# Splitting three of fourteen q/k loads into fp32r parts for the score matmuls

**Profile.** One profiled execution on the slowest core, in us unless ns is written; L12 is line 12 of the kernel. 1 busy time (PEld: TensorE's weight loads), 2 busy tenths in 40 slices (PEclk: granted clock), 3 DMA queues, 4 the chain that ended last, 5 costly groups with the idle time before them and its releaser, 6 DMA issues.

```text
span 1096.4 us, 13519 instructions
## 1 busy us (share of the span) xinstructions
PE 1085.1 (99%) x4888; PEld 911.6 (83%) x4888; DVE 636.6 (58%) x937; ACT 573.4 (52%) x875; POOL 40.3 (4%) x26
## 2 busy tenths in 40 slices
PE   8999999999999999999999999999999999999997
PEld 7878888888888888888888888888888888889897
DVE  6755665556556555555555665655655655555554
ACT  6665755545555454554554554554545555455543
POOL 0150510000000000000000000000000000000000
PEclk9999999999999999999999999999999999999999
DMA  9923000000000000000000000000000000000000
GB/s 350 292 77 96 1 1 20 20 0 19 19 0 19 7 12 8 11 19 0 19 19 0 19 19 0 19 19 0 19 19 0 14 0 19 1 1 20 1 17 18
DMA packets 59351, 33.33 MB, mean 30 GB/s; under 512 B 50369, under 2 KB 54977, under 8 KB 59073
## 3 DMA queue, kind: packets, MB, share of 16 engines
q1 hardware_dynamic: 59328, 33.04, 10.7%
HBM read 26.87 MB, written 6.16 MB: 30 GB/s over the span
## 4 chain that ended last, share of the span: by engine, by line
PE 98%; DMA 1%; DVE 0%; ACT 0%; SPq 0%; DVEq 0%; issue 0%
PE y_acc L447 16%; PE hid L427 16%; PE hid L431 16%; PE y_acc L441 16%; PE hid L429 16%; PE y_acc L443 16%; PE y_acc L390 4%; PE fold_acc L416 1%; DMA qk<-k_dram 1%; SPq L287 0%; ACT w_in_hi L541 0%; DVEq L114 0%; DVE y L699 0%; SPq L288 0%; DVE neg_max L703 0%
## 5 line engine op out<-in xcount | busy, mean ns | idle before, releaser
L758 DVE TENSOR_TENSOR gated_lo<-gated,gated_hi 128x512 fp32r<-128x512 f32 (+1 forms) x384 | 265.9, 692 | 267.6 <-ACT gated_hi L600 267.6
L600 ACT ACTIVATE gated_hi<-gated 128x512 fp32r<-128x512 f32 (+1 forms) x384 | 239.3, 623 | 290.9 <-DVE gated L750 145.9
L447 PE MATMUL y_acc<-gated_lo,w_out_hi 128*128 128x512 f32 (+1 forms) x768 | 295.4, 385 | 0.0
L443 PE MATMUL y_acc<-gated_hi,w_out_hi 128*128 128x512 f32 (+1 forms) x768 | 295.3, 385 | 0.0
L441 PE MATMUL y_acc<-gated_hi,w_out_lo 128*128 128x512 f32 (+1 forms) x768 | 295.2, 384 | 0.0
L595 ACT ACTIVATE ramp<-hid,zero 128x512 f32<-128x512 f32 (+1 forms) x192 | 130.7, 681 | 104.8 <-PE hid L431 102.6
L595 ACT ACTIVATE ramp<-hid,half 128x512 f32<-128x512 f32 (+1 forms) x192 | 130.4, 679 | 97.0 <-PE hid L431 94.7
L753 DVE SCALAR_TENSOR_TENSOR gated<-ramp,hid 128x512 f32<-128x512 f32 (+1 forms) x192 | 129.8, 676 | 87.7 <-ACT ramp L595 86.6
L750 DVE TENSOR_TENSOR gated<-ramp,hid 128x512 f32<-128x512 f32 (+1 forms) x192 | 130.0, 677 | 78.1 <-ACT ramp L595 76.8
L447 PEld LDWEIGHTS y_acc<-gated_lo,w_out_hi 128*128 128x128 f32 x768 | 144.2, 188 | 27.7 <-DVE gated_lo L758 0.3
L443 PEld LDWEIGHTS y_acc<-gated_hi,w_out_hi 128*128 128x128 f32 x768 | 144.2, 188 | 27.4
(11 more groups left out here) (75 smaller groups left out, 548.9 us busy)
## 6 DMA issues: line engine op xcount, KB each, us to landing
v_raw<-v_dram SPq DMA_DIRECT2D x44, 128.0 KB, 2.9
out_dram<-out_sb SPq DMA_DIRECT2D x44, 128.0 KB, 2.4
qk<-q_dram SPq DMA_DIRECT2D x10, 512.0 KB, 11.3
qk<-k_dram SPq DMA_DIRECT2D x10, 512.0 KB, 12.6
raw_a<-w_in_dram SPq DMA_DIRECT2D x4, 512.0 KB, 5.9
raw_b<-w_out_dram SPq DMA_DIRECT2D x1, 2048.0 KB, 14.2
raw_b<-w_in_dram SPq DMA_DIRECT2D x1, 2048.0 KB, 7.6
raw_a<-w_out_dram SPq DMA_DIRECT2D x1, 2048.0 KB, 8.8
```

Source lines behind the costliest of these rows:

```text
L443: nc.tensor.matmul(acc[:, m, 0:n], w_hi[:, f, cols], gated_hi[:, r, 0:n], start=False, stop=False)
L447: mm = nc.tensor.matmul(acc[:, m, 0:n], w_hi[:, f, cols], gated_lo[:, r, 0:n], start=False, stop=(f == NF - 1))
L600: nc.scalar.activation(gated_hi[:, f % GATE_RING, 0:n], gated[:, f % 2, 0:n], ACT.Copy) \
L758: nc.vector.tensor_tensor(gated_lo[:, f % GATE_RING, 0:n], gated[:, f % 2, 0:n], gated_hi[:, f % GATE_RING, 0:n].bitcast(F32), ALU.subtrac ...
```

**Timings so far.**

| what | value |
|---|---|
| median of 3 runs | 1098.08 us (1097.82 to 1098.22) |
| the profiled execution, its time and its span | 1098.22 us and 1096.4 us |
| PE busy, share of the span | 1085.1 us, 99% |
| PEclk over the span | 9 in each of 40 slices |
| stretch of the score matmuls | 10.25 to 49.4 us |
| ScalarE copy of 128x1024 to fp32r (w_in_hi L541) | 1044 ns |
| ScalarE squares of one load of 4 tiles | 2.00 us, one load each 2.56 us |
| VectorE sum of squares L658, 128x1024 | 22 times, 1225 ns each |

**Computes.**

```python
qn = q / (norm(q, axis=1) + 1e-6)             # q, k, v: 1 x 6016 x 256, norm over the 6016 tokens
kn = k / (norm(k, axis=1) + 1e-6)
s = kn.T @ qn / tau                           # 256 x 256
a = exp(s - s.max(-1)); a /= a.sum(-1) + 1e-9
x = v @ a
h = x @ w_in;  x = (h * clip(h + 3, 0, 6) / 6) @ w_out     # 256 -> 2048 -> 256
h = x @ w_in2; out = (max(h, 0) * h) @ w_out2
```

**Change tried.** Loads 4, 6 and 8 (4 tiles each) are split. For each, ScalarE copies the whole slot (128x2048) to qk_hi in fp32r ahead of its squares, GpSimd subtracts to make qk_lo, and TensorE does three fp32r matmuls of 256 columns in the place of one float32 matmul. The buffers are two deep and lie in the memory of w_fold_hi and w_fold_lo. TensorE takes the loads in the order 0, 1, 2, 3, 5, 4, 7, 6, 9, 10, 8, 11, 12, 13. The waits on the count of scored loads follow that order, and the slot of a split load is refilled once its lo is made and its squares are taken.

```diff
--- before.py
+++ after.py
@@ -84,6 +84,9 @@
     assert sum(sizes) == TILES and max(sizes) <= QK_TILES
     loads = [(sum(sizes[:c]), n) for c, n in enumerate(sizes)]
 
+    split_loads = [c for c in range(4, len(loads) - 4, 2)]
+
+    order = sorted(range(len(loads)), key=lambda c: c + 2.5 * (c in split_loads))
     squares = [(c, j, min(2, n - j)) for c, (t, n) in enumerate(loads) for j in range(0, n, 2)]
     squares_of = [sum(1 for s in squares if s[0] <= c) for c in range(len(loads))]
 
@@ -149,6 +152,8 @@
         w_in2_raw = raw_b[:, :].rearrange("p (m f) -> p m f", m=KC)
         w_out2_raw = raw_a[:, :].rearrange("p (f c) -> p f c", c=C)
 
+        qk_hi = w_fold_hi[:, :, :].rearrange("p s (x t c) -> p s x t c", x=2, c=C)
+        qk_lo = w_fold_lo[:, :, :].rearrange("p s (x t c) -> p s x t c", x=2, c=C)
 
         v_raw = sb("v_raw", [P, SQUARES, WIDE], F32)
         v_T = sb("v_T", [P, KC, BANK], F32)
@@ -193,6 +198,8 @@
 
         tau_loaded = sem("tau_loaded")
         sum_zeroed = sem("sum_zeroed")
+        qk_hi_ready = sem("qk_hi_ready")
+        qk_lo_ready = sem("qk_lo_ready")
         qk_loaded = [sem(f"qk_loaded{s}") for s in range(QK_SLOTS)]
         w_in1_loaded = [sem(f"w_in1_loaded{g}") for g in range(GROUPS)]
         w_out1_loaded = sem("w_out1_loaded")
@@ -282,7 +289,10 @@
                 slot = c % QK_SLOTS
                 if c >= QK_SLOTS:
                     was = c - QK_SLOTS
-                    sp.wait_ge(scored, was + 1)
+                    if was in split_loads:
+                        sp.wait_ge(qk_lo_ready, split_loads.index(was) + 1)
+                    else:
+                        sp.wait_ge(scored, order.index(was) + 1)
                     sp.wait_ge(squared, squares_of[was])
                 sp.dma_start(qk[:, slot, 0, 0:n, :], q_tiles[:, t:t + n, :]).then_inc(qk_loaded[slot], 16)
                 sp.dma_start(qk[:, slot, 1, 0:n, :], k_tiles[:, t:t + n, :]).then_inc(qk_loaded[slot], 16)
@@ -333,6 +343,14 @@
 
             nc.gpsimd.memset(sq_sum[:, :, :, :], 0.0).then_inc(sum_zeroed, 1)
 
+            for s, c in enumerate(split_loads):
+                pool.wait_ge(qk_hi_ready, s + 1)
+                if s >= 2:
+                    pool.wait_ge(scored, order.index(split_loads[s - 2]) + 1)
+                nc.gpsimd.tensor_tensor(qk_lo[:, s % 2], qk[:, c % QK_SLOTS], qk_hi[:, s % 2].bitcast(F32),
+                                        ALU.subtract).then_inc(qk_lo_ready, 1)
+
+
             for g in range(GROUPS):
                 cols = slice(g * BANK, (g + 1) * BANK)
                 pool.wait_ge(w_in1_hi_ready, g + 1)
@@ -380,16 +398,24 @@
                 mm.then_inc(norms_summed, 1)
 
 
-            for c, (t, n) in enumerate(loads):
+            for c in order:
                 if c == len(loads) - 2:
                     sum_squares()
-                slot = c % QK_SLOTS
-                pe.wait_ge(qk_loaded[slot], 32 * (c // QK_SLOTS + 1))
+                t, n = loads[c]
+                if c in split_loads:
+                    s = split_loads.index(c)
+                    pe.wait_ge(qk_lo_ready, s + 1)
+                    k_q = [(qk_hi[:, s % 2], qk_hi[:, s % 2]), (qk_hi[:, s % 2], qk_lo[:, s % 2]),
+                           (qk_lo[:, s % 2], qk_hi[:, s % 2])]
+                else:
+                    pe.wait_ge(qk_loaded[c % QK_SLOTS], 32 * (c // QK_SLOTS + 1))
+                    k_q = [(qk[:, c % QK_SLOTS], qk[:, c % QK_SLOTS])]
                 for j in range(n):
                     for m in range(KC):
-                        mm = nc.tensor.matmul(scores[:, m, 0:C], half_of(qk[:, slot, 1, j, :], m),
-                                              qk[:, slot, 0, j, :], start=(t + j == 0),
-                                              stop=(t + j == TILES - 1))
+                        for kk, qq in k_q:
+                            mm = nc.tensor.matmul(scores[:, m, 0:C], half_of(kk[:, 1, j, :], m),
+                                                  qq[:, 0, j, :], start=(t + j == 0),
+                                                  stop=(t + j == TILES - 1))
                 mm.then_inc(scored, 1)
             keep_warm(WARM_SOFTMAX)
             pe.wait_ge(exps_ready, KC)
@@ -526,6 +552,11 @@
             for s, (c, j, n) in enumerate(squares):
                 slot = c % QK_SLOTS
                 act.wait_ge(qk_loaded[slot], 32 * (c // QK_SLOTS + 1))
+                if c in split_loads and j == 0:
+                    at = split_loads.index(c)
+                    if at >= 2:
+                        act.wait_ge(scored, order.index(split_loads[at - 2]) + 1)
+                    nc.scalar.activation(qk_hi[:, at % 2], qk[:, slot], ACT.Copy).then_inc(qk_hi_ready, 1)
                 if s >= SQ_RING:
                     act.wait_ge(summed, s - SQ_RING + 1)
                 nc.scalar.activation(sq[:, s % SQ_RING, :, 0:n, :], qk[:, slot, :, j:j + n, :], ACT.Square) \
@@ -546,7 +577,7 @@
             act.wait_ge(norm_step, 2)
             nc.scalar.activation(norm[:, :], norm[:, :], ACT.Sqrt).then_inc(root_ready, 1)
 
-            act.wait_ge(scored, max(c + 1 for c in range(len(loads)) if c % QK_SLOTS < W_SLOTS))
+            act.wait_ge(scored, max(order.index(c) + 1 for c in order if c % QK_SLOTS < W_SLOTS))
             split_w_in1(0)
             for m in range(KC):
                 split_v(0, m, BANK, v_hi)
```

**Predicted.** TensorE's gapless score matmuls were taken to set the softmax's start, with VectorE's sum of squares as the other path: 10.1 us lost less 3.8 us slack is 6.3, taken as 6 us slower: 1104.0 us, from 1100.0 to 1108.5.

**Effect.** The kernel now needs 1.0% more time.

The changed kernel takes 1109.39 us, median of four runs (1108.57 to 1110.26), against 1097.95 us before on the same chip: ratio 1.0105, 95% interval 1.0091 to 1.0119. It is slower, by 11.4 us. The profiled execution has a span of 1107.8 us, against 1096.4 us.

A forecast was written before the change was run, and what follows sets the result against it.

The forecast's parts named there:

- the second path to the softmax: In the first stage, VectorE's sum of squares: its delay beyond 3.8 us of slack, 6.3 us, reaches the softmax.
- VectorE's lateness: Sum of squares in the first stage: three new GpSimd subtractions hold GpSimd for 14.4 us, so VectorE loses about 10.1 us.
- the lower clock behind TensorE's wait: TensorE's work after waiting for norm_sq, before the last two loads: the prediction had no term for a clock change.
- 70% of the overlap: VectorE instructions with all operands in SBUF, as in the sums: 0.34 of 0.49 us lost while GpSimd runs.
- The slack: VectorE, 96% busy in the first stage, has 3.33 + 0.43 = 3.8 us to spare up to the softmax.
- TensorE's own path: Score matmuls: three split loads save 2.2 us, less 1.3 us of waiting for load 4, a net gain of 0.9 us.
- ScalarE's 5.7 us of copies: ScalarE in the first stage: 6 us of copies, mostly hidden by the ring of three squares once VectorE is late.
- The 0.3 us that were taken off for VectorE's idle time: At the softmax: the 6.3 us delay was lowered to 6 us for overlap with VectorE's idle time.

**Why the prediction was right in direction and cause, and too small in size.**

The main cause of the 11.4 us is that GpSimd's three new subtractions, whose operands are all in SBUF, hold VectorE's sum of squares up: without them the kernel took 1096.71 us, with them 1109.39 us, and added alone to the kernel before they took it to 1105.23 us. The sum of squares is the second path to the softmax, and after 3.7 us of slack its lateness sets the end. The prediction said this, and forecast 1104.0 us, with 1108.5 us as the upper end of its range. The measured time lies 0.9 us above that. Two terms of its sum failed: VectorE's lateness, forecast 10.1 us and measured 12.3, and the lower clock behind TensorE's wait, which it put at nothing and which was 2.7 us in the trace. The terms one by one:

- **The lateness of the sum, forecast 10.1 us, was 12.3 us.** The forecast read a ratio from a short overlap: a subtraction of VectorE grew from 0.69 to 1.03 us with GpSimd running for its first 0.49 us, so it took 70% of the overlap as lost. The reading of that row that fits the later traces is a shutout. The instruction ends 0.54 us after GpSimd, which leaves 0.15 us of its 0.69 for the overlap; in the changed kernel an add of 1.23 us ends 1.09 to 1.10 us after GpSimd, which leaves 0.14 us of an overlap about seven times as long. So it is a fixed start and no share. The long adds took 4.67, 5.25 and 5.27 us against 1.24, a loss of 11.5 us, 1.4 us above the forecast. That is 77% of the 14.8 us of the three subtractions, so that the 70% came near by luck: each subtraction spent part of its time with VectorE idle (0.97 us of the first) or waiting for an add that was already running. The remaining 0.8 us, for which the forecast put nothing, is close to the 0.9 us by which the sum was late with the copies and the order kept and the subtractions gone. The Trainium skill, "SBUF — State Buffer", section "Who interferes with whom" and the page's summary, says that VectorE and GpSimd share one pair of ports under an exclusive lock, and that a VectorE instruction with two SBUF inputs and a GpSimd one that reads SBUF block each other fully, whoever issues first winning. The trace agrees but for the 0.14 us: each of the six adds that started under a subtraction, three here and three with the subtraction added alone to the kernel before, ended 1.09 to 1.10 us after it.
- **The lower clock, forecast at nothing, was 2.7 us in the trace.** The forecast had TensorE waiting for the sum and left out what the waiting does to it. After 4.7 us of idling the granted clock was 0.50 up to 58 us and 1.00 from 59 us, and the sum's matmuls and the last 16 records took 7.03 us in the place of 4.37. With TensorE fed with idle matmuls during the wait, and the sum just as late, these took 4.44 us and the kernel 1106.9 us. The Trainium skill, "TensorE: Matmul & The Clock Gate", section "What's actually happening", describes such a gate with levels of 1.2 and 2.4 GHz that follow activity; the 0.50 and 1.00 of these windows agree with the levels.
- **The slack, forecast 3.8 us, was 3.7 us, in part by luck.** The sum was ready at 41.34 us, and TensorE came for it at 45.06 us; that is the slack. The forecast added two stretches in which VectorE idles, 3.33 us before it reads the reduced sums and 0.43 us before the softmax. The second is no slack, as TensorE does the last 16 records only behind the sum: with TensorE kept busy the 0.43 us were still there, with the sum 12 us late. With the terms measured, 12.3 - 3.7 + 2.7 = 11.3 us, and the start of the softmax moved from 49.53 to 60.85 us, 11.3 us; the span grew by 11.4 us.
- **TensorE's own path, forecast 0.9 us shorter (2.2 us of gain less 1.3 us of waiting), was 3.9 us longer, and this did not show.** The gain by load is there: fp32r records step 0.12 us at the full clock, as the timeline of TensorE in the changed kernel shows, so that a split load takes 24 x 0.12 = 2.9 us and not 3.5, 1.8 us for three. The wait for load 4 was 0.28 us.

```profile
22.10 0.28 PE L416 MATMUL y_acc<-w_fold_lo,w_fold_hi 128*128 128x256 f32 x1
22.22 0.28 PE L416 MATMUL y_acc<-w_fold_hi,w_fold_lo 128*128 128x256 f32 x1
```

  But TensorE then waited 2.64 us for load 6, of which the forecast said nothing, and took that load's records at the lower clock in 4.49 us. The long add of VectorE had held ScalarE's squares, and they the copy. So TensorE came to the sum at 49.01 us in the place of 45.06; the sum ended at 53.66 us, so that the sum set the end all the same. With the subtractions gone the softmax started 1.70 us earlier than before, which is the gain coming through in that trace; over all runs the ratio was 0.9992, with 1 inside the interval.
- **ScalarE's 5.7 us of copies, forecast to be mostly hidden, were.** With the copies and the order kept and the subtractions gone, the sum was 0.9 us late, within the slack.

So the steps that failed are VectorE's lateness, 10.1 us where it was 12.3 (a loss read as a proportion where it was a shutout, 1.4 us too little, and the copies and the order at nothing, 0.8 us), and a wait of TensorE priced as time only, without the clock that it costs (2.7 us). The 0.3 us that were taken off for VectorE's idle time did not come either.

**What to carry to other kernels.**

Work moved to GpSimd is not free for VectorE when both read their operands from SBUF: here VectorE lost 11.5 us to three subtractions that it does itself in 6.9 us. Before adding such an instruction, find what VectorE does at that time and how much slack that has. For a VectorE instruction with two SBUF inputs that starts under it, count what is left of the GpSimd instruction as lost, less the 0.14 us of these traces. Then follow who waits for VectorE: here ScalarE's squares, its next copy, the next subtraction and TensorE were late in turn. If TensorE then waits for several microseconds, add what the work behind the wait takes at the lower clock: 7.03 us in the place of 4.37 here, after 4.7 us of idling.

**What the runs showed of the hardware that had not been expected.**

The shutout works both ways and by whole instructions: a VectorE add that is in flight keeps its 1.22 to 1.24 us, and the GpSimd subtraction that meets it is longer. With three such subtractions added alone to the kernel before, they took 4.50, 3.91 and 4.41 us, having met adds that ran on for 1.03, 0.46 and 0.94 us; less that, all three are 3.45 to 3.47 us.

A wait of TensorE shorter than the one at the sum also had the lower clock behind it: in the changed kernel it idled 2.64 us before load 6, and the granted clock was 0.50 from 32 to 34 us. After the 0.28 us before load 4 it stayed at 1.00.

Not every VectorE instruction is held off. In the kernel before, this one has one input in PSUM and takes its usual 0.69 us, though it lies wholly under a GpSimd subtraction that runs from 60.83 to 63.24 us:

```profile
61.36 0.69 DVE L753 SCALAR_TENSOR_TENSOR gated<-ramp,hid 128x512 f32<-128x512 f32 x1 [0.77 <-ACT ramp L595]
```

The Trainium skill, "SBUF — State Buffer", section "Who interferes with whom", says that a VectorE instruction with at most one SBUF input, outside its two-port modes, does not contend with GpSimd, which agrees. Whether squares read from PSUM would free the sum in this kernel was not tried.

Nor did a GpSimd memset, which only writes, hold an add in the one short overlap that there is: with the three subtractions gone and the lo parts set to zero at the start, the memset runs from 2.31 to 5.82 us, and an add of 128x512 that starts at 5.49 us under it takes its usual 0.69 us.
